# Reordering the helper work of a fused attention, mixing and expert kernel: denominators, logits jobs, row stores, mixed-row buffers, score banks

**Profiler page.** One profiled execution on the slowest core, in us unless ns is written; L12 is line 12 of the kernel. 1 busy time (PEld: TensorE's weight loads), 2 busy tenths in 40 slices (PEclk: granted clock), 3 DMA queues, 4 the chain that ended last, 5 costly groups with the idle time before them and its releaser, 6 DMA issues.

```text
span 1303.3 us, 21867 instructions
## 1 busy us (share of the span) xinstructions
PE 1121.0 (86%) x8018; PEld 827.1 (63%) x8019; DVE 761.9 (58%) x1624; ACT 635.8 (49%) x1069; POOL 402.8 (31%) x458
## 2 busy tenths in 40 slices
PE   4767899898798988799989888898689999999996
PEld 2555678786677877678777777787434444444443
DVE  6999898968988978978978967700601000000010
ACT  3565676756677766667776656743011111111110
POOL 1223445333345433343454333522021111111111
PEclk8576799989799988889999979998679999999998
DMA  6710001210000310000000000046014340441010
GB/s 147 214 30 8 2 1 40 48 31 19 13 2 14 74 31 19 13 1 2 13 2 13 2 13 2 7 173 233 13 49 163 142 169 33 162 164 35 31 40 4
DMA packets 81737, 70.83 MB, mean 54 GB/s; under 512 B 61991, under 2 KB 61991, under 8 KB 81642
## 3 DMA queue, kind: packets, MB, share of 16 engines
q1 hardware_dynamic: 74898, 53.54, 13.2%
q0 software_dynamic: 4000, 11.28, 2.6%
q10 hardware_dynamic: 2744, 4.74, 1.2%
HBM read 60.08 MB, written 11.27 MB: 55 GB/s over the span
## 4 chain that ended last, share of the span: by engine, by line
PE 66%; ACT 17%; issue 8%; POOL 5%; SPq 1%; DVE 1%; DMA 1%; ACTq 0%; POOLq 0%; DVEq 0%
PE PM L1047 13%; PE PS L1151 12%; PE PM L1167 9%; PE PTR L999 8%; PE PM L1044 6%; PE PTR L985 6%; PE PS L970 4%; POOL BIG L483 3%; ACT BIG L594 3%; ACT BIG L589 3%; ACT BIG L600 2%; PE PS L1167 2%; ACT MT L627 2%; ACT BIG L606 2%; PE PTR L1161 1%
## 5 line engine op out<-in xcount | busy, mean ns | idle before, releaser
L787 DVE MAX8 TOP<-BIG 128x8 f32<-128x576 f32 x576 | 407.1, 746 | 46.5 <-ACT BIG L600 46.4
L796 DVE MATCH_REPLACE8 BIG<-TOP,BIG 128x576 f32<-128x576 f32 x432 | 317.0, 740 | 0.0
L483 POOL TENSOR_TENSOR BIG<-BIG 128x576 f32<-128x576 f32 x144 | 199.9, 1409 | 139.7 <-ACT BIG L589 136.9
L1047 PE MATMUL PM<-XM,WMIX 128*128 128x192 f32 (+3 forms) x1344 | 223.5, 319 | 7.7 <-ACT KSQ L658 6.8
L1047 PEld LDWEIGHTS PM<-XM,WMIX 128*128 128x128 f32 x1344 | 201.0, 197 | 27.5 <-issue 15.6
L918 DVE TENSOR_SCALAR WMIX<-PS 128x512 f32<-128x512 f32 x22 | 15.2, 692 | 271.9 <-PE PS L1151 271.9
L1151 PE MATMUL PS<-BIG,WMIX 128*128 x352 | 161.7, 603 | 5.5 <-ACT WMIX L724 4.6
L1044 PE MATMUL PM<-KSQ,WMIX 128*128 128x192 f32 (+3 forms) x896 | 155.4, 330 | 0.2 <-ACT SG L662 0.2
L985 PE MATMUL PTR<-C,BIG 128*128 128x128 f32 x576 | 97.9, 314 | 66.2 <-ACT BIG L594 65.6
L1044 PEld LDWEIGHTS PM<-KSQ,WMIX 128*128 128x128 f32 x896 | 141.6, 206 | 14.4 <-issue 12.7
L999 PE MATMUL PTR<-BIG 128*64 128x65 f32 x2880 | 115.0, 243 | 20.1 <-ACT BIG L606 20.1
(11 more groups left out here) (131 smaller groups left out, 980.0 us busy)
## 6 DMA issues: line engine op xcount, KB each, us to landing
BIG<-in_moe_w SPq DMA_DIRECT2D x16, 2048.0 KB, 13.5
x_rows<-XROW ACTq DMA_DIRECT2D x24, 192.0 KB, 2.1
BIG<-in_k SPq DMA_DIRECT2D x32, 128.0 KB, 2.5
BIG<-in_q SPq DMA_DIRECT2D x32, 128.0 KB, 2.5
BIG<-in_v SPq DMA_DIRECT2D x32, 128.0 KB, 2.4
WMIX<-in_moe_w_k SPq DMA_DIRECT2D x1, 2048.0 KB, 8.9
WMIX<-in_moe_w_v SPq DMA_DIRECT2D x1, 2048.0 KB, 16.9
WMIX<-in_moe_w_r SPq DMA_DIRECT2D x1, 1024.0 KB, 11.0
```

The lines of the kernel that those rows point to most:

```text
L483: nc.gpsimd.tensor_tensor(P[:, t, :], SC[n % 3][:, t, :], P[:, t, :], ALU.subtract).then_inc(sub_done, 1)
L787: nc.vector.max(TOP[:, n % 2, t, 8 * r:8 * r + 8], src[:, t, :]).then_inc(top, 1)
L796: nc.vector.match_replace(WK[:, t, :], TOP[:, n % 2, t, 8 * r:8 * r + 8], src[:, t, :], NEG).then_inc(top, 1)
L1047: last = nc.tensor.matmul(o, (wk if kind == "k" else wr)[:, c, f * 128:(f + 1) * 128], XM[:, "kr".index(kind), c, 0:n], start=(c == 0), st ...
```

**Old kernel.**

- Time, median of 3: 1303.43 us (1301.6 to 1313.6)
- The profiled execution's own time: 1305.11 us
- Its span in the profile: 1303.3 us
- TensorE (PE) matmuls busy: 1121.0 us, 86%
- VectorE (DVE) busy: 761.9 us, 58%
- ScalarE (ACT) busy: 635.8 us, 49%
- GpSimd (POOL) busy: 402.8 us, 31%
- Chain that ended last, by engine: PE 66%, ACT 17%, issue 8%, POOL 5%, DVE 1%
- Costliest group: 576 MAX8 of line 787: 407.1 us on VectorE

**Computes.**

```python
def reference(...):                     # B, H, S, D = 4, 8, 576, 64; DM = 512; FF = 1024; E = 8
    scores = q @ k.T / sqrt(D)
    kth = np.partition(scores, -32, axis=-1)[..., -32:-31]
    scores = np.where(scores >= kth, scores, -1e9)
    attn = np.exp(scores - scores.max(-1, keepdims=True))
    attn = attn / (attn.sum(-1, keepdims=True) + 1e-9)
    x = heads_to_rows(attn @ v)                          # (B, S, DM)

    x_prev = shifted by one token, zero first
    xk = mu_k * x + (1 - mu_k) * x_prev
    xr = mu_r * x + (1 - mu_r) * x_prev
    k = np.maximum(xk @ w_k, 0.0)
    x = sigmoid(xr @ w_r) * (k * k @ w_v)

    logits, local_gate = x @ w_gate, sigmoid(x @ w_local)
    e = argmax(logits) where s == 0 or local_gate < 0.5, else the expert of the token before
    out = softmax(logits)[e] * (np.maximum(x @ w1[e], 0.0) @ w2[e])
```

**Modification.**

- GpSimd's order in a slot: normalizing comes after squares and gates, and the denominators before the sums of mixed rows.
- VectorE takes the reciprocals after the third pair of maxima of a step instead of the second.
- One logits job for all the 96-row groups that a block finishes, instead of one job each.
- Row stores are issued by SyncE, in the order of the slots, together with the loads of q, k and v; the loads of expert weights follow behind the last slot.
- Mixed rows have two buffers, so that a block's mixing waits for the products of the block before the last; the schedule allows three mixing units a slot instead of two.
- The first batch is cut into four blocks instead of three, and a place of a slot may finish at most two jobs (A, C) or one (B).
- The second head's scores lie 960 columns behind the first's instead of 576: its 512 full keys have a bank of their own, and both 64-key tails share the bank between. The tail of k is stored once.

```diff
-    _cuts = [(0, 192, 1), (192, 384, 2), (384, 576, 4)] if _b < B - 1 else [(513, 576, 4), ...]
+    if _b == 0:
+        _cuts = [(0, 128, 0), (128, 256, 1), (256, 384, 2), (384, 576, 4)]
+    elif _b < B - 1:
+        _cuts = [(0, 192, 1), (192, 384, 2), (384, 576, 4)]
...
+def logits_of(i):
+    b = BLOCKS[i][0]
+    last = [max(j for j, (b_, t0, n, _) in enumerate(BLOCKS) if b_ == b and t0 < (f + 1) * RC and t0 + n > f * RC) for f in range(CH)]
+    return [f for f in range(CH) if last[f] == i]
...
+ENDS = {"A": 2, "B": 1, "C": 2}
...
-            while (room > 0 or k > NSTEPS) and (started or todo):
+            ends = ENDS[place] if k <= NSTEPS else 99
+            while ends > 0 and (room > 0 or k > NSTEPS) and (started or todo):
...
-        free = 2 if k < NSTEPS - SPB else 4 if k <= NSTEPS else 2 * DC
+        free = 3 if k < NSTEPS - SPB else 4 if k <= NSTEPS else 2 * DC
...
-                        finished.get((kind, i - 1, x), (k + 1, ""))[0] <= k
+                        finished.get((kind, i - 2, x), (k + 1, ""))[0] <= k
...
-        XM = sb("XM", [128, 2, DC, NMAX])
+        XM = sb("XM", [128, 2, 2, DC, NMAX])
...
-        PS = pb("PS", [128, 3, 512])
-        PSF = PS.rearrange("p b x -> p (b x)")
-        PTR = pb("PTR", [128, 3, 512])
+        SIX = pb("SIX", [128, 6, 512])
+        PS, PTR = SIX[:, 0:3, :], SIX[:, 3:6, :]
+        SCORES = SIX.rearrange("p b x -> p (b x)")[:, 0:2 * (1536 - S)].rearrange("p (t x) -> p t x", t=2)[:, :, 0:S]
...
@@ SyncE
-            for b in range(1, B):
-                for p in range(PAIRS):
-                    load_kq(b * PAIRS + p)
-                if b + 1 < B:
-                    load_v(b + 1)
+            def store_rows(j):
...
+                wait(sp, job_out, j + 1)
+                sp.dma_start(x1_dram[S * b + RC * f:S * b + RC * (f + 1), :], XROW[0:RC, i % 2, :]).then_inc(row_stored[i % 2], 16)
+
+            for k in range(NSLOTS):
+                for g in range(PAIRS, B * PAIRS):
+                    if OUT_AT[PLACE_OF["T", g - 2, 0]] == k:
+                        load_kq(g)
+                if k % SPB == 1 and 2 <= k // SPB + 1 < B:
+                    load_v(k // SPB + 1)
+                for place in PLACES:
+                    for j in EVICT.get((k, place), []):
+                        if JOBS[j][0] == "g":
+                            store_rows(j)
...
@@ GpSimd
-                if i > 0:
-                    wait(pool, job_done, last_job("kr"[w], i - 1) + 1)
+                if i > 1:
+                    wait(pool, job_done, last_job("kr"[w], i - 2) + 1)
...
-                if k - 2 in SEEN:
-                    normalize(k - 2)
                 for place in PLACES:
                     for j in EVICT.get((k, place), []):
                         if JOBS[j][0] == "k":
                             squares(j)
                         if JOBS[j][0] == "v":
                             gate(j)
+                if k - 2 in SEEN:
+                    normalize(k - 2)
+                if k - 1 in SEEN:
+                    denominators(k - 1)
                 for i, w, c in MIX_AT.get(k, []):
                     add_mix(i, w, c)
-                if k - 1 in SEEN:
-                    denominators(k - 1)
...
@@ ScalarE
-                nc.scalar.activation(SC[n % 3].rearrange("p t s -> p (t s)"), PSF[:, 0:2 * S], ACT.Copy, scale=float(D) ** -0.5).then_inc(s_ready, 1)
+                nc.scalar.activation(SC[n % 3], SCORES, ACT.Copy, scale=float(D) ** -0.5).then_inc(s_ready, 1)
...
-                    wait(act, job_out, j + 1)
-                    act.dma_start(x1_dram[S * b + RC * f:S * b + RC * (f + 1), :], XROW[0:RC, i % 2, :]).then_inc(row_stored[i % 2], 16)
                 else:
-                    nc.scalar.activation(LG[:, at // CH, at % CH, :], bank[0:RC, 0:E + 1], ACT.Copy).then_inc(job_out, 1)
+                    fs = logits_of(at)
+                    got = bank[0:RC, 0:len(fs) * (E + 1)].rearrange("p (f e) -> p f e", e=E + 1)
+                    nc.scalar.activation(LG[:, BLOCKS[at][0], fs[0]:fs[-1] + 1, :], got, ACT.Copy).then_inc(job_out, 1)
...
@@ VectorE
-                    if r == 1:
+                    if r == 2:
                         reciprocals(n)
...
@@ TensorE, scores
-                for slot, o0, o1 in ((0, FULL * 128, S), (1, 2 * 512, 2 * S), (0, 0, FULL * 128), (1, S, 2 * 512)):
+                for slot, tail in ((0, True), (1, False), (0, False), (1, True)):
                     rows = slice(64 * slot, 64 * slot + 64)
-                    if (slot, o0) == (1, S):
+                    if slot and tail:
                         wait(pe, tails_done, n + 1)
+                    keys = slice(FULL * 128, S) if tail else slice(0, FULL * 128)
...
+                        o = PS[:, 1, (512 - REST) * slot:(512 - REST) * slot + REST] if tail else PS[:, 2 * slot, :]
```

More of the change, by code:

```diff
@@ L53 @@
 for _b in range(B):
-    _cuts = [(0, 192, 1), (192, 384, 2), (384, 576, 4)] if _b < B - 1 else [(513, 576, 4), (0, 128, 0), (128, 256, 1), (256, 384, 2), (384, 513, 3)]
+    if _b == 0:
+        _cuts = [(0, 128, 0), (128, 256, 1), (256, 384, 2), (384, 576, 4)]
+    elif _b < B - 1:
+        _cuts = [(0, 192, 1), (192, 384, 2), (384, 576, 4)]
+    else:
+        _cuts = [(513, 576, 4), (0, 128, 0), (128, 256, 1), (256, 384, 2), (384, 513, 3)]
     BLOCKS += [(_b, _t0, _t1 - _t0, _b * CPB + _c) for _t0, _t1, _c in _cuts]
@@ L81, in parts_of @@
         return [cost] * (len(slices_of(job)) * (2 if kind == "v" else 1))
-    return [{"K": 0.45, "Q": 0.45, "T": 0.25, "X": 0.45, "l": 0.8, "g": 0.45}[kind]]
+    return [{"K": 0.45, "Q": 0.45, "T": 0.25, "X": 0.45, "l": 1.4, "g": 0.45}[kind]]
 ROOM = {"A": 2.9, "B": 1.4, "C": 1.5}
+ENDS = {"A": 2, "B": 1, "C": 2}
 KQ_FIRST = [(kind, g, 0) for g in range(2) for kind in "KQT"]
@@ L100, in schedule @@
         todo.append(("X", q, 0, chunk_end(q) + 3))
-    ahead = {}
-    for i, (b, t0, n, q) in enumerate(BLOCKS):
-        ahead.update(((b, t), i) for t in range(t0, t0 + n))
     for i, (b, t0, n, q) in enumerate(BLOCKS):
@@ L107, in schedule @@
         for f in range(CH):
-            if max(ahead[b, t] for t in range(f * RC, (f + 1) * RC)) == i:
-                todo += [("l", b * CH + f, i, 0), ("g", b * CH + f, i, 0)]
+            if f in logits_of(i):
+                todo.append(("g", b * CH + f, i, 0))
+        if logits_of(i):
+            todo.append(("l", i, 0, 0))
     rank = {"K": 0, "Q": 0, "T": 0, "X": 1, "l": 2, "g": 2, "v": 2, "r": 2, "k": 2}
@@ L124, in available @@
         if kind in "lg":
-            return all(scaled.get((x, y), k) < k for y in range(packed(x, DC)[1]))
+            i = at if kind == "l" else x
+            return all(scaled.get((i, y), k) < k for y in range(packed(i, DC)[1]))
         return True
@@ L147, in schedule @@
                     started = None
+                    ends -= 1
                     finished[job[:3]] = (k, place)
@@ L161, in schedule @@
                 if free and (i, w, c) not in mixed and drained.get(("X", q, 0), k + 1) <= k and all(
-                        finished.get((kind, i - 1, x), (k + 1, ""))[0] <= k
+                        finished.get((kind, i - 2, x), (k + 1, ""))[0] <= k
                         for kind, total in ((("k", FC),) if w == 0 else (("r", DC),))
-                        for x in range(packed(i - 1, total)[1] if i else 0)):
+                        for x in range(packed(i - 2, total)[1] if i > 1 else 0)):
                     mixed[i, w, c] = k
@@ L177 @@
 NJOBS = len(JOBS)
+OUT_AT = {j: k for (k, _), js in EVICT.items() for j in js}
+OUT_AT.update((j, 0) for j in range(len(KQ_FIRST)))
 MIX_ORDER = [u for k in sorted(MIX_AT) for u in MIX_AT[k]]
@@ L282, in build @@
         KQS = [carve(2 * CPB * 128).rearrange("p (w c h d) -> p w c h d", w=2, c=CPB, h=2) for _ in range(2)]
-        KQT = [carve(PAIRS * (2 * S + REST)).rearrange("p (n s) -> p n s", n=PAIRS) for _ in range(2)]
+        KQT = [carve(PAIRS * 2 * S).rearrange("p (n w s) -> p n w s", n=PAIRS, w=2) for _ in range(2)]
         V = [carve(H * CPB * (D + 1)).rearrange("p (h c d) -> p h c d", h=H, c=CPB) for _ in range(2)]
@@ L427, in _ @@
             load_v(1)
-            for b in range(1, B):
-                for p in range(PAIRS):
-                    load_kq(b * PAIRS + p)
-                if b + 1 < B:
-                    load_v(b + 1)
+            def store_rows(j):
+                _, at, _ = JOBS[j]
+                b, f = at // CH, at % CH
+                i = count_to("g", j) - 1
+                wait(sp, job_out, j + 1)
[10 more added lines that the diff above has]
+                            store_rows(j)
             def load_expert(e):
@@ L507, in add_mix @@
                 wait(pool, mt_done, 2 * (u + 1))
-                if i > 0:
-                    wait(pool, job_done, last_job("kr"[w], i - 1) + 1)
-                nc.gpsimd.tensor_tensor(XM[:, w, c, 0:n], MT[:, u % 2, 0, 0:n], MT[:, u % 2, 1, 0:n], ALU.add).then_inc(mix_done, 1)
```

(43 more changed lines are left out.)

**Outcome.** New time over old: 1.0208, so slower.

The changed kernel takes 1335.8 us (median of 4 runs, 1335.18 to 1336.39); the kernel before took 1308.51 us (1301.6 to 1315.74) beside it. The ratio is 1.0208, with a 95% interval of 1.014 to 1.0276: 27 us slower, where 46 us faster was forecast. The profiled execution spans 1334.4 us, 31.1 us more than that of before.

The account below looks back on a forecast made before the run. The prediction took VectorE to set the pace of the attention steps, TensorE close behind. Counting a little over half of the denominator wait as won, 1303 - 46 = 1257 us; range 1228 to 1290.

Parts of the forecast that it names:

- 84.4 us wait for denominators: VectorE's wait from 100 to 840 us for the reciprocals' denominators, made last by GpSimd; nearly all to go, 46 us won.
- VectorE set the pace of the steps: Attention steps: VectorE bounds them, TensorE close behind; VectorE works 83 to 86 us per 100, some 89 without the wait.
- TensorE needs 73 to 88.5 us of each 100 at full clock: Attention steps: about 73 us in the light stretch, 88.5 in the heavy one, where TensorE cannot run without gaps.
- The blocks, the second buffer, fewer logits jobs and the new score banks: Smaller blocks at the start, second mixed-row buffer, logits jobs and score-bank order: a few us together, spent on new waits.
- The weights were to slide into the routing: 13 MB of expert weights, loaded after the last row store, move from 860 to 900 us; should just fit, 0 to 5 us.

**Why the prediction was wrong.**

**Main cause of the measured outcome.** The change re-places TensorE's jobs, by three of its parts: a limit on how many jobs may finish in a place, one merged and dearer logits job a block, and a finer cut of the first batch. With these three undone and all the rest of the change kept, the kernel took 1301.2 us (ratio to before 0.9989, 0.9968 to 1.0009); with them 1335.8 us (1.0208, 1.014 to 1.0276). So together they cost 2.2%, as much as the whole loss. In the changed kernel the loss is seen as 19.2 us of jobs that run behind the last attention step instead of within the steps, 9.4 us in the steps, and 3.7 us in the routing (of which below).

The three are not independent. The limit alone (with a second buffer of mixed rows) on the kernel before made it 1.57% slower, by putting 22.6 us of jobs behind the last step; but taking it out of the changed kernel gave nothing (1340.0 us): the stretch behind the last step shrank from 69.9 to 52.7 us, and the steps ended 18.3 us later. With neither limit nor four blocks, undoing the merged logits jobs alone took the ratio from 1.0123 to 0.9989. In those two traces TensorE makes as many products within the steps (from 40 us to the last step's output) and is idle for as long (133 us), but with the merged jobs it is busy 709.1 us instead of 682.4, at a granted clock of 0.87 instead of 0.91. Its waits for a PSUM bank before transposes, 22.2 us instead of 14.5, are a smaller part. What in the schedule lowers the clock stays open. The finer cut cost nothing alone on the kernel before (1.0013). That undoing covered the merging, its cost in the schedule and the order of the two jobs at once; which of the three shifts the schedule was not separated, nor was it tried in the full change with its limit.

**Over half of the 84.4 us wait for denominators was counted as won, 46 us: wrong, and the step that failed.** The wait went (84.4 to 19.0 us), and nothing was won. With the new order of denominators and reciprocals as the only change the kernel took 1304.5 us beside 1305.2 (ratio 0.999, 0.9971 to 1.001), with 61.5 us less waiting for denominators and 49.1 us more for scores. The prediction let VectorE set the pace of the steps. But VectorE had run ahead of TensorE and ScalarE: before, the scores had been ready for over 1 us when it came to them in 44 of 72 steps, with the new order in 8. The wait only took back that lead. The wait for scores was small before (31.4 us) because VectorE, held up elsewhere, came late itself. Of the 79 us between the forecast 1257 and the measured 1336 us, 46 are this step; 27 are the loss that the parts above make, and some 5 lie in the kernel before, which took 1308.5 us beside the changed one and not 1303.

**TensorE needs 73 to 88.5 us of each 100 at full clock, so it was taken to leave room: wrong as a bound.** The sum is right, but in these steps TensorE gets its work neither at full clock nor without gaps: over the steps before it was idle 121.7 us, and its granted clock was 0.89. It stands in a loop with ScalarE and VectorE (top 32, ReLU, exponentials, transposes, product, scores), and after one gap of 3.89 us the same 16 products took 5.02 us instead of 2.87. A slot with few jobs is not a short slot. When 22.6 us of jobs were taken out of the steps of the kernel before, TensorE was busy 12.5 us less and idle 11.1 us more, and the steps ended 1.4 us earlier.

**The blocks, the second buffer, fewer logits jobs and the new score banks were counted as a few us together, spent again on new waits: the term that was mis-sized.** Counted as nothing, the parts that place jobs cost some 29 us (1.0208 less 0.9989, times 1308). The schedule that they change was not worked out in the prediction. The limit on finished jobs was not priced at all, though it decides how much is left when the steps end: 60.9 us of jobs by the schedule's own costs instead of 43.5, and the stretch grew from 50.7 to 69.9 us. With two mixing units a slot instead of three the changed kernel took 1326.2 us, 9.6 us less by medians (1.0164 instead of 1.0208, with intervals that overlap). ScalarE makes these units between a step's output and the next ReLU and scores; but in the trace TensorE is not idle for less time with two, it is busy 13.0 us less at a granted clock of 0.89 instead of 0.87.

**The weights were to slide into the routing for 0 to 5 us: right in size, with another mechanism, so in part luck.** The routing took 41.7 us instead of 38.0. The weights were not late: at the first expert tile the trace shows no wait for them. But the routing's own small transfer (two of 9 KB each) now goes out while they stream, and VectorE waits 6.26 us for it instead of 2.52: the whole 3.7 us. All seven kernels of these runs that load the weights so late show 6.2 to 6.5 us there, and all four that load them early 2.5 us. The late loading by itself, without the other stores, was not tried.

**The other parts.** With the stores by SyncE, the second buffer with three units and the new score banks kept, and the three job parts undone, the last step's output came at 855.0 us in its trace, 10.6 us earlier than with the new order alone. From the first product of a step's scores to the last, the median fell from 1.50 to 1.35 us over the steps, which goes with the new score banks; 72 times 0.15 makes 10.8 us, an estimate, and the share of each part was not measured. The time as a whole was not measurably better than before (0.9989).

**What to carry to other kernels.**

Before a wait is counted as a gain, look at whether the engine that waits is ahead of the others: if the work it comes to next is always ready, the wait is a lead being given back, and taking it away moves it to the next place. In a kernel with a static schedule, print the schedule before and after the change and add up what is left at the end and what each engine in order has ahead of the shared path; a cost or a limit changed for one small job moves dozens of others. And undo parts together as well as singly: here no single part undone from the full change (limit, blocks, mixing rate) gave back more than 10 of 27 us, while limit, blocks and merged logits jobs together gave back all. And where two traces have the same products and the same idle time, compare the granted clock.

**What the runs showed of the hardware that was not expected.**

- A wait of TensorE was paid twice. While it mostly waited, the granted clock fell from 1.00 to 0.50, and 16 products of 128x192 took 5.02 us; some 9 us later, at 1.00, the same 16 took 2.87 us. The Trainium skill, "TensorE: Matmul & The Clock Gate", section "Part 1: The HAM clock gate", says that the throttled clock is the default and that activity releases it. The trace agrees: the clock came back in the midst of busy TensorE work, at about 694.5 us.
- Two kernels whose steps hold as many products and as much idle time of TensorE differed by 27 us there: 709.1 us busy at a granted clock of 0.87, 682.4 us at 0.91.
- Two small transfers of the routing, for which VectorE waited 2.52 us, took 3.7 us longer while the expert weights streamed on another queue.
